# Attention scores from full-height contractions: high and low keys stacked in one operand

## What was changed

The keys now lie twice on the partitions with all 576 columns: the upper 64 partitions become the high part of the keys and the lower 64 their low part, in one operand of 128 rows. ScalarE writes the high part into a small ring beside zeros, and one GpSimd subtraction (keys minus zeros, keys minus high part) makes both parts, in two steps of 288 columns for each head. A unit's scores are four matmuls of 128 rows and 288 columns (the high and the low part of the queries, for each half of the keys) in place of six of 64 rows; a tail unit has eight in place of twelve. The low-by-low product is now included. At most one head is split in a slot, and where two were split in one, some are split earlier. A load of keys brings twice the bytes. The outputs of the attention go straight into the ring of the feed-forward's input, instead of through two buffers of one tile.

```diff
@@ -126,6 +126,7 @@
     QRING = 3
     RAW = 4
     SCORES = 5
+    KEPT = 3
     qgroups = []
     q_of = {}
     for u in units:
@@ -156,8 +157,11 @@
             k_load_slot.setdefault(last_use[b - 1, h] - 1, []).append((b, h))
     k_order = sorted(first_use, key=lambda bh: (first_use[bh], bh))
     k_split_slot = {}
-    for n, bh in enumerate(k_order):
-        k_split_slot.setdefault(first_use[bh] - 3, []).append(n)
+    slot = T
+    for n, (b, h) in reversed(list(enumerate(k_order))):
+        freed = last_use[b - 1, h] + 1 if b > 0 else -1
+        slot = max(min(first_use[b, h] - 3, slot - 1), freed)
+        k_split_slot.setdefault(slot, []).insert(0, n)
     q_blanks = [n for n, group in enumerate(qgroups) if group[0].tail]
     k_split_of = {bh: n for n, bh in enumerate(k_order)}
     v_load_slot = {}
@@ -197,6 +201,7 @@
 
         xt_at = at[0]
         xt_hi = place("xT_hi", [P, KC, RING * P], F32R)
+        xt_raw = place("xT_raw", [P, KC, RING * P], offset=at[0])
         xt_lo = place("xT_lo", [P, KC, RING * P], F32R)
         xt_end = at[0]
         y_turned = place("yT_of_tiles", [P, KC, RING * P], offset=xt_at)
@@ -213,14 +218,14 @@
 
 
         attention_at = at[0]
-        keys_hi, keys_lo, keys_raw = place_split("kT_halves", [P, H, HALF])
+        keys_raw = place("kT_raw", [P, H, S], offset=at[0])
+        keys = place("kT_high_low", [P, H, S], F32R)
+        under = place("zeros_over_kT_high", [P, KEPT, HALF], F32R)
         vals = place("v_rows", [P, FULL + 1, PAIRS, 2 * D])
         q_hi, q_lo, q_raw = place_split("qT_twice", [P, QRING, 2 * P])
         sc = place("scores", [P, SCORES, S])
         wk = place("work", [P, 2, S])
         pt = place("weights_T", [P, 2, FULL + 1, P])
-        tail_raw = place("tail_xT", [P, KC, P])
-        tile_raw = place("tile_xT", [P, KC, P])
         attention_end = at[0]
 
 
@@ -253,6 +258,7 @@
         w_in = [sem(f"w_in{i}") for i in range(2 * FB)]
         blank_set, ident_set, floor_set, zeros_set, power_set = (
             sem("blank_set"), sem("ident_set"), sem("floor_set"), sem("zeros_set"), sem("power_set"))
+        under_set = sem("under_set")
         w_high, w_split = sem("w_high"), sem("w_split")
         scored, copied = sem("scored"), sem("copied")
         chain, chain_late = sem("chain"), sem("chain_late")
@@ -367,8 +373,7 @@
                 if b > 0:
                     sp.wait_ge(scored, last_use[b - 1, h] + 1)
                 for half in (0, 1):
-                    sp.dma_start(keys_raw[half * D:half * D + D, h, :], kT[b][:, h, half * HALF:(half + 1) * HALF]
-                                 ).then_inc(k_in[h], DMA)
+                    sp.dma_start(keys_raw[half * D:half * D + D, h, :], kT[b][:, h, :]).then_inc(k_in[h], DMA)
 
             def load_v(b, j):
                 if b > 0:
@@ -481,18 +486,23 @@
                 if u.t < RAW:
                     pe.wait_ge(q_in[n % QRING], 2 * DMA)
                     pe.wait_ge(k_in[u.head], 2 * DMA)
-                    products = ((q_raw, keys_raw),)
-                else:
-                    pe.wait_ge(q_split, n - Q_RAW + 1)
-                    pe.wait_ge(k_split, k_split_of[u.batch, 2 * u.pair + 1 if u.tail else u.head] + 1)
-                    products = ((q_hi, keys_hi), (q_hi, keys_lo), (q_lo, keys_hi))
-                after(pe, copied, u.t)
-                parts = ((0, 2 * u.pair), (1, 2 * u.pair + 1)) if u.tail else ((place_, u.head),)
-                terms = [(e, h, l, r) for e, h in parts for l, r in products]
-                for i, (e, h, l, r) in enumerate(terms):
+                    after(pe, copied, u.t)
                     for half in (0, 1):
                         rows = slice(half * D, half * D + D)
-                        mm = pe.matmul(ps[:, half, 0:HALF], l[rows, n % QRING, e * P:(e + 1) * P], r[rows, h, :],
+                        mm = pe.matmul(ps[:, half, 0:HALF], q_raw[rows, n % QRING, place_ * P:(place_ + 1) * P],
+                                       keys_raw[rows, u.head, half * HALF:(half + 1) * HALF], start=True, stop=True)
+                    mm.then_inc(scored, 1)
+                    return
+                last = k_split_of[u.batch, 2 * u.pair + 1 if u.tail else u.head]
+                pe.wait_ge(q_split, n - Q_RAW + 1)
+                pe.wait_ge(k_split, 2 * last + 2)
+                pe.wait_ge(copied, u.t)
+                parts = ((0, 2 * u.pair), (1, 2 * u.pair + 1)) if u.tail else ((place_, u.head),)
+                terms = [(e, h, q) for e, h in parts for q in (q_hi, q_lo)]
+                for half in (0, 1):
+                    for i, (e, h, q) in enumerate(terms):
+                        mm = pe.matmul(ps[:, half, 0:HALF], q[:, n % QRING, e * P:(e + 1) * P],
+                                       keys[:, h, half * HALF:(half + 1) * HALF],
                                        start=(i == 0), stop=(i == len(terms) - 1))
                 mm.then_inc(scored, 1)
 
@@ -645,7 +655,10 @@
             def k_high_part(n):
                 b, h = k_order[n]
                 sc_e.wait_ge(k_in[h], (b + 1) * 2 * DMA)
-                high(keys_hi[:, h, :], keys_raw[:, h, :]).then_inc(k_high, 1)
+                for half in (0, 1):
+                    i = 2 * n + half
+                    after(sc_e, k_split, i - KEPT + 1)
+                    high(under[D:P, i % KEPT, :], keys_raw[D:P, h, half * HALF:(half + 1) * HALF]).then_inc(k_high, 1)
 
             def copy_scores(u):
                 sc_e.wait_ge(scored, u.t + 1)
@@ -674,22 +687,20 @@
             def copy_x(u):
                 e = event_of[u.t]
                 sc_e.wait_ge(attended, e + 1)
+                tile = R + u.batch // 2 if u.tail else u.tile
+                cols = x_columns(tile)
+                if u.pair == 0 and seq_of[tile] >= RING:
+                    sc_e.wait_ge(h_done, (seq_of[tile] - RING) // GN * FC + FC)
                 if u.tail:
-                    half = u.batch % 2
-                    if u.pair == 0 and half == 0 and u.batch > 0:
-                        sc_e.wait_ge(x_split, seq_of[R + u.batch // 2 - 1] + 1)
-                    to = tail_raw[:, u.pair, half * D:(half + 1) * D]
-                    high(to, ps[:, B_OUT, 0:D]).then_inc(x_out, 1)
+                    at_col = cols.start + u.batch % 2 * D
+                    high(xt_raw[:, u.pair, at_col:at_col + D], ps[:, B_OUT, 0:D]).then_inc(x_out, 1)
                 else:
-                    if u.pair == 0 and u.tile > 0:
-                        sc_e.wait_ge(x_split, seq_of[u.tile - 1] + 1)
-                    high(tile_raw[:, u.pair, :], ps[:, B_OUT, 0:P]).then_inc(x_out, 1)
+                    high(xt_raw[:, u.pair, cols], ps[:, B_OUT, 0:P]).then_inc(x_out, 1)
 
             def x_high_part(tile):
                 sc_e.wait_ge(x_out, event_of[last_unit_of[tile]] + 1)
                 after(sc_e, y_saved[seq_of[tile] % RING], seq_of[tile] // RING * DMA)
-                raw = tail_raw if tile >= R else tile_raw
-                high(xt_hi[:, :, x_columns(tile)], raw[:, :, :]).then_inc(x_high, 1)
+                high(xt_hi[:, :, x_columns(tile)], xt_raw[:, :, x_columns(tile)]).then_inc(x_high, 1)
 
             def tanh_step(i):
                 sc_e.wait_ge(h_done, i + 1)
@@ -843,6 +854,7 @@
 
             nc.vector.memset(best[:, :, 0:1], 0.0).then_inc(floor_set, 1)
             nc.vector.memset(vals[0:P - REST, FULL, :, :], 0.0).then_inc(zeros_set, 1)
+            nc.vector.memset(under[0:D, :, :].bitcast(F32), 0.0).then_inc(under_set, 1)
             for s in range(-1, LAST + 1):
                 new, old = unit(s), unit(s - 1)
                 if new:
@@ -907,8 +919,8 @@
             def x_low_part(tile):
                 po.wait_ge(x_high, seq_of[tile] + 1)
                 cols = x_columns(tile)
-                raw = tail_raw if tile >= R else tile_raw
-                nc.gpsimd.tensor_tensor(xt_lo[:, :, cols], raw[:, :, :], xt_hi[:, :, cols], ALU.subtract).then_inc(x_split, 1)
+                nc.gpsimd.tensor_tensor(xt_lo[:, :, cols], xt_raw[:, :, cols], xt_hi[:, :, cols], ALU.subtract
+                                        ).then_inc(x_split, 1)
 
             def blank_q(n):
                 po.wait_ge(scored, qgroups[n - QRING][-1].t + 1)
@@ -921,11 +933,14 @@
 
             def k_low_part(n):
                 b, h = k_order[n]
-                po.wait_ge(k_high, n + 1)
                 if b == 0 and h < RAW:
                     po.wait_ge(scored, RAW)
-                nc.gpsimd.tensor_tensor(keys_lo[:, h, :], keys_raw[:, h, :], keys_hi[:, h, :], ALU.subtract
-                                        ).then_inc(k_split, 1)
+                for half in (0, 1):
+                    i = 2 * n + half
+                    cols = slice(half * HALF, (half + 1) * HALF)
+                    po.wait_ge(k_high, i + 1)
+                    nc.gpsimd.tensor_tensor(keys[:, h, cols], keys_raw[:, h, cols], under[:, i % KEPT, :], ALU.subtract
```

(2 more changed lines are left out.)

## The computation

```python
scores = scale * np.matmul(q, k.transpose(0, 1, 3, 2))
kth = np.partition(scores, -top_k, axis=-1)[..., -top_k:-top_k + 1]     # top_k = 32
scores = np.where(scores >= kth, scores, -1000000000.0)
scores = scores - np.max(scores, axis=-1, keepdims=True)
attn = np.exp(scores)
attn = attn / (np.sum(attn, axis=-1, keepdims=True) + 1e-09)
attn_out = np.matmul(attn, v)
# x: (2304, 512), the heads side by side
h = x @ w1_in;  g = h - np.tanh(h);  x = g @ w1_out
h = x @ w2_in;  g = np.where(h > 0.0, h, np.exp(np.minimum(h, 0.0)) - 1.0);  out = g @ w2_out
```

## The kernel as it stood

| | before |
|---|---|
| time, median of 3 (lowest to highest) | 1189.02 us (1187.31 to 1189.31) |
| span of the profiled execution | 1187.3 us (its own time is the 1187.31 us of the runs) |
| PE busy, whole span | 1134.3 us (96%) |
| DVE busy, whole span | 846.0 us (71%) |
| ACT busy, whole span | 727.7 us (61%) |
| POOL busy, whole span | 662.9 us (56%) |
| last MAX8 of the search starts | 712.6 us |
| DVE idle before the first MAX8 of a unit, total | 14.0 us, of which 5.67 us before the very first one |
| chain that ended last | PE 90%, POOL 5%, DVE 2% |
| granted clock, mean | 0.975 |

### One profiled run, no edit

The page is one execution under the profiler, slowest core; times in us unless marked ns, Lnnn a source line. Parts: engine busy times, 40 slices in busy tenths (PEclk is TensorE's granted clock), DMA queues, the critical chain, the costliest instruction groups (busy, mean ns, idle before and its releaser), DMA issues.

```text
span 1187.3 us, 23778 instructions
## 1 busy us (share of the span) xinstructions
PE 1134.3 (96%) x8552; PEld 995.0 (84%) x8552; DVE 846.0 (71%) x1679; ACT 727.7 (61%) x1741; POOL 662.9 (56%) x1085
## 2 busy tenths in 40 slices
PE   4668999999999999999999999999999999999997
PEld 2456999999999999999999999988888888888886
DVE  7999999999999999999999991545422223223121
ACT  4888888888888888888888884444322222222221
POOL 3899778877779777779777773012222222222221
PEclk9766999999999999999999999999999999999999
DMA  5340012001021010121100102530020020010000
GB/s 172 101 135 19 14 46 81 17 16 34 22 75 47 15 33 8 32 66 51 33 15 15 33 1 72 196 125 1 1 72 1 1 72 1 0 54 1 1 36 18
DMA packets 53028, 51.34 MB, mean 43 GB/s; under 512 B 9136, under 2 KB 40368, under 8 KB 52912
## 3 DMA queue, kind: packets, MB, share of 16 engines
q1 hardware_dynamic: 52912, 49.83, 14.1%
HBM read 40.37 MB, written 9.44 MB: 42 GB/s over the span
## 4 chain that ended last, share of the span: by engine, by line
PE 90%; POOL 5%; DVE 2%; issue 1%; ACT 0%; DMA 0%; SPq 0%; POOLq 0%
PE ps L542 19%; PE ps L560 17%; PE ps L577 17%; PE ps L598 17%; PE ps L521 7%; PE ps L495 7%; PE ps L506 5%; POOL w_in_lo L905 2%; POOL w_out_lo L905 1%; PE ps L507 1%; DVE best L820 1%; DVE work L829 1%; POOL bias_and_sums L945 1%; POOL scores L950 1%; POOL qT_twice_lo L919 0%
## 5 line engine op out<-in xcount | busy, mean ns | idle before, releaser
L820 DVE MAX8 best<-work 128x8 f32<-128x576 f32 x432 | 310.7, 747 | 0.1
L1000 POOL TENSOR_TENSOR elu_lo<-elu_h,elu_hi 128x512 fp32r<-128x512 f32 x72 | 92.8, 1289 | 357.9 <-ACT elu_hi L632 357.9
L829 DVE MATCH_REPLACE8 work<-best,work 128x576 f32<-128x576 f32 x288 | 214.1, 743 | 0.0
L885 DVE TENSOR_SCALAR exp_h<-exp_h 128x512 f32<-128x512 f32 x72 | 30.8, 428 | 239.9 <-ACT exp_h L773 239.9
L542 PE MATMUL ps<-xT_hi,w_in_hi 128*128 128x256 f32 x576 | 176.9, 307 | 1.8 <-POOL xT_lo L911 1.8
L560 PE MATMUL ps<-gT_hi,w_out_hi 128*128 128x256 f32 x576 | 172.8, 300 | 0.4 <-DVE gT_lo L841 0.4
L773 ACT ACTIVATE exp_h<-ps 128x512 f32<-128x512 f32 x72 | 43.1, 598 | 199.0 <-PE ps L577 199.0
L542 PE MATMUL ps<-xT_lo,w_in_hi 128*128 128x256 f32 x576 | 163.5, 284 | 0.0
L542 PE MATMUL ps<-xT_hi,w_in_lo 128*128 128x256 f32 x576 | 163.3, 283 | 0.0
L560 PE MATMUL ps<-gT_hi,w_out_lo 128*128 128x256 f32 x576 | 162.2, 282 | 0.0
L560 PE MATMUL ps<-gT_lo,w_out_hi 128*128 128x256 f32 x576 | 161.9, 281 | 0.0
(11 more groups left out here) (75 smaller groups left out, 2934.4 us busy)
## 6 DMA issues: line engine op xcount, KB each, us to landing
qT_twice_raw<-qT SPq DMA_DIRECT2D x128, 64.0 KB, 2.2
w_in_raw<-w_in SPq DMA_DIRECT2D x8, 1024.0 KB, 5.4
w_out_raw<-w_out SPq DMA_DIRECT2D x8, 1024.0 KB, 5.4
kT_halves_raw<-kT SPq DMA_DIRECT2D x64, 72.0 KB, 2.3
ffn_yT<-yT_of_tiles SPq DMA_DIRECT2D x18, 256.0 KB, 2.7
v_rows<-v SPq DMA_DIRECT2D x16, 256.0 KB, 2.9
yT_raw<-ffn_yT SPq DMA_DIRECT2D x4, 1024.0 KB, 5.4
out<-out_rows SPq DMA_DIRECT2D x16, 256.0 KB, 2.5
```

What stands on the lines that cost most here:

```text
L820: nc.vector.max(best[:, u.t % 3, 1 + n * EIGHT:1 + (n + 1) * EIGHT], src).then_inc(done, 1)
L829: nc.vector.match_replace(wk[:, u.t % 2, :], best[:, u.t % 3, 1 + n * EIGHT:1 + (n + 1) * EIGHT], src, LOWEST).then_inc(chain if n < 2 els ...
L1000: nc.gpsimd.tensor_tensor(g2_lo[:, f % 2, :], g2[:, f % 2, :], g2_hi[:, f % 2, :], ALU.subtract).then_inc(g2_split, 1)
```

## Expected

The prediction took the unchanged search on VectorE to set the pace. From 1189 us it took 2 for scores, added 3 for first-batch splits, 1.5 for later splits and 0.5 for the first load: 1192 us, range 1184 to 1199.

## Measured

The edit cost 0.71% of the run time.

The changed kernel takes 1196.48 us (median of 4 runs, 1196.28 to 1198.27) beside 1189.09 us for the kernel before (1187.31 to 1189.31). The ratio is 1.0071, with a 95% interval of 1.0057 to 1.0085: slower by 0.7%, about 7 us. The profiled execution of the changed kernel has a span of 1194.5 us, 7.2 us longer than the 1187.3 us of before. Single executions of the kernel before lie between 1187.3 and 1189.6 us, most of them close to 1187.4 or to 1189.3; beside the experiments its median was 1187.38 us (8 runs) for the first four and 1189.22 us (13 runs) for the fifth, so times are compared by the ratio where that matters. The span is about 1.8 us shorter than the time of the same execution: one of 1189.09 us has a span of 1187.3 us and one of 1187.29 us a span of 1185.5 us.

The account below looks back on a forecast made before the run.

Parts of the forecast that it names:

- The direction: Whole kernel: slower was the likeliest outcome, at chance 0.42, against 0.33 for the same and 0.25 for faster.
- The search sets the pace, and is not changed itself: VectorE's search, busy 50.00 of 50 us from 300 to 350 us, sets the pace and stays unchanged.
- TensorE gains 0 to 0.2 us a unit from dropping the 64-row form: Score block on TensorE: slow steps around the 64-row form mostly vanish, saving 0 to 0.2 us a unit.
- Of which the search gets back 2 us in all: Search on VectorE: of TensorE's gain, only 2 us in all shortens its waits for scores.
- the 7.9 us of waiting: Search over 560 us of attention: it waited 7.9 us for scores; cheaper scores win back only part.
- the strongest way to end not slower: TensorE starves the search, splits hide in slot slack, all but 2 of 7.9 us return: about 1184 us.
- The splits leak 3 us in the first batch and 0.5 us in each later one, 4.5 us in all: Keys' split, mainly GpSimd: four heads late in the first 100 us cost 3 us; three later batches 0.5 us each.
- ScalarE's 14 us of added work: Keys' split on ScalarE: two roundings instead of one of 451 ns, 14 us more for 32 heads.
- The larger first load costs 0.5 us: Kernel start: the larger first load of keys adds about 0.5 us.

Follow-up runs that it names:

- the first four: Changed kernel with split roundings and subtractions once each; only subtractions once; only roundings once; both twice without the ring wait: 1181.41, 1195.06, 1192.07, 1194.50 us.
- the fifth: Changed kernel with one GpSimd subtraction for a head, two ScalarE roundings and no wait before the second rounding: 1186.72 us, ratio 0.9985.
- one step each: Changed kernel with one rounding and one subtraction of 288 columns for a head, both score halves from the first 288 keys: 1181.41 us, ratio 0.9946.

## Afterwards

### Why the prediction was right in direction and short in size

**The main cause.** The kernel became slower because the split of the keys into a high and a low part was doubled: two roundings on ScalarE and two subtractions on GpSimd for each head, where there was one of each, in slots that had too little room for them. With one rounding and one subtraction for a head and everything else of the change in place, the kernel took 1181.41 us, 0.54% below the kernel before; with both doubled it took 1196.48 us, 0.71% above. At the start of the last unit's search the two are 14.7 us apart, and all but 0.3 us of that arose in the four stretches in which keys are split, where the searches of two units, mostly 4.82 us apart, stand up to 7.1 us apart.

**The direction** was forecast: slower, 1192 us in a range of 1184 to 1199. The measured 1196.48 us lies in the range, but the step is 7.4 us (interval of the ratio 1.0057 to 1.0085) where 3 was forecast. That it landed in the range owes something to luck: two terms were far too small, on opposite sides of the sum.

**The search sets the pace, and is not changed itself**: held. Its first MAX8 took 756 ns against 755, and from 300 to 350 us, where no keys are split, it was busy for all 50 us as before.

**TensorE gains 0 to 0.2 us a unit from dropping the 64-row form**: held, 0.17 us. Where the scores stand between two 128-row blocks, the slow steps on both sides vanish and 0.27 us are saved; where they follow the weights' application, which has a form of its own, a slow step stays and 0.07 us are saved. **"Of which the search gets back 2 us in all"**: this term was mis-sized. With one step each, the last unit's search began 5.5 us earlier than before in spite of a start 0.7 us later, so 6.2 us came back, and 2.0 us more behind the search: 8.2 us. That is more than the 7.9 us of waiting from which the prediction took at most a part, since the win behind the search was not in its sum. TensorE had been barely ahead of the search (the scores of unit 60 began at 300.00 us and its search at 301.46), so each group of tail units, which need more of TensorE, stopped the search; with a faster TensorE that lead grows before the tail units come, and it is still there at the end (the last scores began 2.2 us ahead of their search before, 4.5 us with one step each and with the change). The prediction had named this, that TensorE is what starves the search, as the strongest way to end not slower, and the mechanism was at work; its other half, that the splits hide in the slack of the slots, was not so, and they outweighed it.

**The splits leak 3 us in the first batch and 0.5 us in each later one, 4.5 us in all**: this is the step that failed most. Against the kernel with one rounding and one subtraction they cost 14.7 us: 4.0 in the first batch, where the estimate from GpSimd's 38.62 of 40 busy us was near, but 2.8, 3.6 and 4.0 us in the later three, against 0.5 each. (These are the differences between the units ahead of and behind each split; 0.3 us more arose between.) The estimate itself said that a slot of about 4.8 us, with 3.7 us of GpSimd work on average, more than fills up with a split. Two subtractions of 0.81 us make that 5.3 us, 0.5 us too much for one slot; over the eight slots of a batch that would be about 4 us, near what was measured, but 0.5 us was put down for the whole batch. GpSimd's load alone is not the account either, though: the slack that counts is the one per slot along the circle of ScalarE's cut, its rounding of g, GpSimd's subtractions and the bias of the next cut, and the added steps overfill it: with GpSimd's doubled subtraction alone the slots of that stretch averaged 5.11 us and the kernel took 1192.07 us; with ScalarE's doubled rounding alone, free of any wait, 5.00 us and 1186.72 us. Eight such slots in a row use up what lead there is, and then the delay reaches the search: in the changed kernel the cuts in that stretch stand 5.32 us apart on average, and the last four searches there stand 5.02 to 5.78 us apart.

**ScalarE's 14 us of added work were named and given no price, and the ring of three was not looked at.** The ring holds the rounded keys of three half heads. ScalarE's second rounding waits until GpSimd is done with the first half of the head before, which in this program happens in the middle of the same slot. With GpSimd's work as before, ScalarE's doubled rounding with this wait cost 13.7 us (1195.06 us) and without it about 5. In the full change the same wait is worth only 2 us (1194.50 us without it), because GpSimd's own queue is late by nearly as much. The parts do not add up: 5 us for the rounding, 8 for its wait and 11 for the subtraction stand against 15 together; delays on two engines that wait for each other in every slot overlap.

**The larger first load costs 0.5 us**: held, 0.59 us: the first scores waited for their keys until 5.62 us instead of 5.03, and the first MAX8 began at 7.67 us instead of 7.08.

What stays open: whether a ring of more entries would give the 2 us back in the full change with a true low part; it wasn't tried.

### What to carry to other kernels

When a change moves work to engines that are not the bottleneck, don't ask for their busy share but for the spare time in the very slots that get the work: ScalarE was 82% busy from 300 to 350 us before the change, but in the two slots with keys at 361.39 and 365.90 us it stood idle for only 0.49 and 0.59 us, and a further rounding takes 0.44. A hand-over buffer used twice as often in the same slot can turn into a wait in the middle of an in-order queue; put its price on the waiting engine, not on the one waited for. And when two engines wait for each other in each slot, undo the additions one at a time and both together, since neither alone shows its share.

### What the runs showed of the hardware

- Two 64-row matmuls of 288 columns in different halves of the array start as one and their pairs stand 0.13 to 0.14 us apart; single 128-row matmuls of 288 columns stand 0.13 us apart, both at a granted clock of 1.00. The Trainium skill's "TensorE: Matmul & The Clock Gate", under "Part 3: Packing small matmuls", says that matmuls in different row groups run concurrently, and the trace agrees. So stacking two products into the height of the array brought no fewer array passes here (four against three pairs); the gain was the missing change of form, 0.27 us net where the block of 1.03 us became one of 0.76.
- The rounding of 288 columns on 64 partitions took 438 ns on ScalarE (mean from 100 to 660 us), that on 128 partitions 451 ns: half the partitions saved almost nothing.
- A load of 144 KB landed 2.9 us after its issue, one of 72 KB 2.3 us after: twice the bytes for 0.6 us.
